# Strided attention ahead of two MLP stages: scores, masks and row maxima taken for two units at a time

## What was changed

Units are taken in 28 pairs. The scores and masks of both units of a pair share two PSUM banks, two heads of each unit to a bank, and pairs alternate between banks 2, 3 and 4, 5. One mask matmul serves both units where they have the same mask. One maximum on VectorE and one scaling on GpSimd serve a pair. At step m TensorE does the scores of pair m+1, the transposes of unit 2m, the values of unit 2m-1, the q and k transposes of two units six ahead, the transposes of unit 2m+1 and the values of unit 2m. The loops of all four engines are written out for all pairs. The transposing and copying of probabilities, the values and the normalising are still done one unit at a time, in banks 6 and 7.

```diff
+PAIRS = NU // 2
 QKB = 7
 VB = 7
-LEAD = 4
+LEAD = 6
...
-        scales = c("scales", [P, HL])
-        raw_max = c("raw_max", [P, 2, HL])
-        neg_max = c("neg_max", [P, 2, HL])
+        scales = c("scales", [P, 2 * HL])
+        raw_max = c("raw_max", [P, 2, 2 * HL])
+        neg_max = c("neg_max", [P, 2, 2 * HL])
...
+        def score_bank(n, half):
+
+            return 2 + 2 * (n // 2 % 2) + half
+
+
+        def score_no(n, ch):
+
...
-            def scale_max(j, n):
-                _, _, nq, _, _ = unit(j)
-                r = j % 2
-                pool.wait_ge(raw_max_ready, n + 1)
-                if not (isinstance(n, int) and n < 2):
-
-                    pool.wait_ge(probs_ready, n - 1)
+            def scale_max(m):
+                _, _, nq, _, _ = unit(2 * m % UNITS)
+                r = m % 2
+                pool.wait_ge(raw_max_ready, m + 1)
+                if m >= 2:
+
+                    pool.wait_ge(probs_ready, 2 * m - 2)
                 pool.tensor_tensor(neg_max[0:nq, r, :], raw_max[0:nq, r, :], scales[0:nq, :], ALU.mult)\
                     .then_inc(max_ready, 1)
 
-            def attn_step(b, n, j, more=True):
-
-                if more:
-                    scale_max((j + 2) % UNITS, n + 2)
-                store(b if j else b - 1, (j - 1) % UNITS, n - 1)
-
             pool.wait_ge(scales_set, 1)
-            scale_max(0, 0)
-            scale_max(1, 1)
-            scale_max(2, 2)
-            with pool.Fori(0, B - 1) as b:
-                for j in range(1, UNITS + 1):
-                    attn_step(b + j // UNITS, b * UNITS + j, j % UNITS)
-            for n in range((B - 1) * UNITS + 1, NU):
-                attn_step(B - 1, n, n % UNITS, more=n + 2 < NU)
+            scale_max(0)
+            for m in range(PAIRS):
+                if m + 1 < PAIRS:
+                    scale_max(m + 1)
+                for n in (2 * m - 1, 2 * m):
+                    if n >= 0:
+                        store(n // UNITS, n % UNITS, n)
...
-            def copy_qkT(j, w, first=False):
-
+            def copy_qkT(w):
+                j = w % UNITS
                 local, t, nq, _, _ = unit(j)
                 act.wait_ge(qkT_ready, w + 1)
-                if not first:
-
-                    act.wait_ge(scores_ready, w - QSB + 1)
+                if w >= QSB:
+
+                    act.wait_ge(scores_ready, (w - QSB) // 2 + 1)
                 src = ps[:, j % 2, 0:4 * nq].rearrange("p (c s) -> p c s", c=4)
                 dst = qk_local[:, :, t * QT:(t + 1) * QT] if local else qk_class[:, t % QSB, :, :]
                 act.activation(dst, src, ACT.Copy).then_inc(qkT_copied, 1)
 
-            def exps(j, n, first=False):
-                _, _, nq, nk, _ = unit(j)
-                act.wait_ge(max_ready, n + 1)
-                if not first:
+            def exps(n):
+                _, _, nq, nk, _ = unit(n % UNITS)
+                act.wait_ge(max_ready, n // 2 + 1)
+                if n >= 2:
 
                     act.wait_ge(probsT_ready, n - 1)
                 for ch in range(HL):
-                    at = ch % 2 * 2 * P
-                    last = act.activation(probs[0:nq, j % 2, ch, 0:nk],
-                                          ps[0:nq, 2 + 2 * (j % 2) + ch // 2, at:at + nk], ACT.Exp,
-                                          bias=neg_max[0:nq, j % 2, ch:ch + 1], scale=SCALE)
+                    no = score_no(n, ch)
+                    at = no % HL * P
+                    last = act.activation(probs[0:nq, n % 2, ch, 0:nk], ps[0:nq, score_bank(n, ch // 2), at:at + nk],
+                                          ACT.Exp, bias=neg_max[0:nq, n // 2 % 2, no:no + 1], scale=SCALE)
                 last.then_inc(probs_ready, 1)
 
-            def attn_step(n, j, more=True, tile=True):
-                if more:
-                    exps((j + 1) % UNITS, n + 1, first=isinstance(n, int) and n == 0)
-                if tile:
-                    copy_qkT((j + LEAD) % UNITS, n + LEAD, first=isinstance(n, int) and n + LEAD < QSB)
-
-            for w in range(LEAD):
-                copy_qkT(w, w, first=True)
-            exps(0, 0, first=True)
-            for j in range(2):
-                attn_step(j, j)
-            with act.Fori(0, B - 1) as b:
-                for j in range(2, UNITS + 2):
-                    attn_step(b * UNITS + j, j % UNITS)
-            for n in range((B - 1) * UNITS + 2, NU):
-                attn_step(n, n % UNITS, more=n + 1 < NU, tile=n + LEAD < NU)
+            for w in range(4):
+                copy_qkT(w)
+            for n in range(2):
+                exps(n)
+            for m in range(PAIRS):
+                for w in (2 * m + 4, 2 * m + 5):
+                    if w < NU:
+                        copy_qkT(w)
+                for n in (2 * m + 2, 2 * m + 3):
+                    if n < NU:
+                        exps(n)
...
-            def row_max(j, n):
-                _, _, nq, nk, _ = unit(j)
-                r = j % 2
-                dve.wait_ge(scores_ready, n + 1)
-                if not (isinstance(n, int) and n < 2):
-
-                    dve.wait_ge(max_ready, n - 1)
-                src = ps[0:nq, 2 + 2 * r:4 + 2 * r, :].rearrange("p b (c n) -> p (b c) n", c=2)[:, :, 0:nk]
+            def row_max(m):
+                _, _, nq, nk, _ = unit(2 * m % UNITS)
+                r = m % 2
+                dve.wait_ge(scores_ready, m + 1)
+                if m >= 2:
+
+                    dve.wait_ge(max_ready, m - 1)
+                src = ps[0:nq, 2 + 2 * r:4 + 2 * r, :].rearrange("p b (c n) -> p (b c) n", c=4)[:, :, 0:nk]
                 dve.tensor_reduce(raw_max[0:nq, r, :], src, AX.X, ALU.max, negate=True).then_inc(raw_max_ready, 1)
...
-            def attn_step(n, j, b_off=None, more=True):
-                if more:
-                    row_max((j + 2) % UNITS, n + 2)
-                copy_probsT(j, n)
-                if not (isinstance(n, int) and n == 0):
-                    normalise(b_off, (j - 1) % UNITS, n - 1)
-
...
-            row_max(0, 0)
-            row_max(1, 1)
-            for n in range(XO + 1):
-                attn_step(n, n)
-            with dve.Fori(0, B - 1) as b:
-                for j in range(XO + 1, UNITS + XO + 1):
-                    attn_step(b * UNITS + j, j % UNITS, b_off=b + (j - 1) // UNITS)
-            for n in range((B - 1) * UNITS + XO + 1, NU):
-                attn_step(n, n % UNITS, b_off=B - 1, more=n + 2 < NU)
-
-                if n == NU - 3:
+            row_max(0)
+            for m in range(PAIRS):
+                if m + 1 < PAIRS:
+                    row_max(m + 1)
+                for n in (2 * m, 2 * m + 1):
+                    copy_probsT(n % UNITS, n)
+                    if n:
+                        normalise((n - 1) // UNITS if n > XO else None, (n - 1) % UNITS, n - 1)
+
+                if m == PAIRS - 2:
...
-            def scores(j, n):
-                local, t, nq, nk, mask = unit(j)
-
-                pe.wait_ge(qkT_copied, n + (2 if local and t == 0 else 1))
-                if not (isinstance(n, int) and n < 2):
-
-                    pe.wait_ge(probs_ready, n - 1)
+            def scores(m):
+                units = [(n, n % UNITS) for n in (2 * m, 2 * m + 1)]
+                _, _, nq, nk, _ = unit(units[0][1])
+                masks = [unit(j)[4] for _, j in units]
+
+                pe.wait_ge(qkT_copied, 2 * m + 2)
+                if m >= 2:
+
+                    pe.wait_ge(probs_ready, 2 * m - 2)
                 for half in range(2):
-                    both = ps[0:nq, 2 + 2 * (j % 2) + half, :].rearrange("p (c n) -> p c n", c=2)[:, :, 0:nk]
-                    mm_(both, ident_b[:, 0:nq], mask[:, 0:nk].unsqueeze(1).to_broadcast([P, 2, nk]),
-                        start=True, stop=False)
-                for ch in range(HL):
-                    half, pair = ch // 2, ch % 2
-                    rows = slice(half * DH, (half + 1) * DH)
-                    if local:
-                        qs = qk_local[rows, pair, t * QT:(t + 1) * QT]
-                        ks = qk_local[rows, 2 + pair, key0(t):key0(t) + P]
+                    heads = ps[0:nq, score_bank(2 * m, half), :].rearrange("p (c n) -> p c n", c=HL)[:, :, 0:nk]
+                    if masks[0] is masks[1]:
+                        mm_(heads, ident_b[:, 0:nq], masks[0][:, 0:nk].unsqueeze(1).to_broadcast([P, HL, nk]),
+                            start=True, stop=False)
                     else:
-                        qs, ks = (qk_class[rows, t % QSB, at, :] for at in (pair, 2 + pair))
-                    last = mm_(ps[0:nq, 2 + 2 * (j % 2) + half, pair * 2 * P:pair * 2 * P + nk], qs, ks,
-                               start=False, stop=pair == 1)
+                        for i in range(2):
+                            mm_(heads[:, 2 * i:2 * i + 2, :], ident_b[:, 0:nq],
+                                masks[i][:, 0:nk].unsqueeze(1).to_broadcast([P, 2, nk]), start=i == 0, stop=False)
```

(55 more changed lines are left out.)

## What the kernel has to compute

```python
B, H, S, D = q.shape                      # 4, 8, 576, 64, float32
rel = pos[:, None] - pos[None, :]
mask_local = (rel >= 0) & (rel < 32)
mask_strided = (rel >= 0) & (pos[None, :] % 32 == pos[:, None] % 32)
scores = np.matmul(q, k.transpose(0, 1, 3, 2)) / np.sqrt(D)
scores = np.where(mask of the head, scores, -1e9)   # heads 0-3 local, 4-7 strided
scores = scores - np.max(scores, axis=-1, keepdims=True)
attn = np.exp(scores)
attn = attn / (np.sum(attn, axis=-1, keepdims=True) + 1e-09)
x = (attn @ v), rows (b, s), columns (h, d)         # 2304 x 512
x = moe(x)     # one of 8 experts for each row: relu(x @ w1[e]) @ w2[e], times two gates
out = (silu(n(x) @ w_gate) * (n(x) @ w_val)) @ w_out   # n: RMS norm with gain rms_g
```

## Baseline

| what | value |
|---|---|
| median of 3 runs | 940.4 us (939.29 to 940.76) |
| the profiled execution | 940.01 us, its span 938.4 us |
| PE busy over the span | 915.7 us (98%) |
| DVE busy over the span | 454.1 us (48%) |
| window 80 to 100 us, of 20 us: PE, DVE, ACT, POOL busy | 19.42, 16.36, 13.40, 7.47 us |
| granted TensorE clock in that window | 1.00 |
| chain that ended last, share of PE | 95% |

### Profiler output for the unedited kernel

How to read it: one execution, slowest core, us unless ns; L and a number is a source line. 1 busy time by engine, 2 the same in 40 slices (tenths; PEclk the granted TensorE clock), 3 DMA queues, 4 the chain that set the end, 5 groups by cost and what they waited for, 6 DMA issues and landing times.

```text
span 938.4 us, 16792 instructions
## 1 busy us (share of the span) xinstructions
PE 915.7 (98%) x5593; PEld 802.8 (86%) x5594; DVE 454.1 (48%) x756; ACT 326.2 (35%) x765; POOL 284.6 (30%) x310
## 2 busy tenths in 40 slices
PE   9999995999999999999999999999999999999998
PEld 6888872888888888888889999999999999999997
DVE  5888868855517366464074332323333333333223
ACT  5666671444444443444332212212122112121111
POOL 2333353368667577774210000100010011001000
PEclk9999996999999999999999999999999999999999
DMA  7777773666436266455040000100010001000000
GB/s 167 184 182 178 212 271 104 211 192 212 134 134 224 90 211 196 141 157 166 14 146 1 23 23 1 41 16 11 23 34 11 22 22 45 0 0 21 13 1 34
DMA packets 94070, 90.77 MB, mean 97 GB/s; under 512 B 65712, under 2 KB 66160, under 8 KB 94032
## 3 DMA queue, kind: packets, MB, share of 16 engines
q1 hardware_dynamic: 82480, 63.75, 22.8%
q0 software_dynamic: 7808, 19.96, 6.5%
q10 hardware_dynamic: 3744, 6.58, 1.9%
HBM read 74.24 MB, written 16.02 MB: 96 GB/s over the span
## 4 chain that ended last, share of the span: by engine, by line
PE 95%; DVE 2%; ACT 1%; POOL 1%; issue 1%; ACTq 0%; DVEq 0%
PE ps L1621 32%; PE ps L1639 16%; PE ps L1539 15%; PE ps L1520 14%; PE ps L1381 4%; PE ps L1359 3%; PE ps L1369 2%; PE ps L1551 2%; PE ps L1335 2%; PE ps L1493 1%; PE ps L1349 1%; PE ps L1437 1%; PE ps L1425 1%; PE ps L1323 1%; PE ps L1598 1%
## 5 line engine op out<-in xcount | busy, mean ns | idle before, releaser
L1621 PE MATMUL ps<-n_t,arena 128*128 (+1 forms) x1728 | 312.8, 335 | 0.0
L1621 PEld LDWEIGHTS ps<-n_t,arena 128*128 128x128 f32 x1728 | 303.4, 188 | 6.1
L1639 PE MATMUL ps<-arena,u_split 128*128 128x512 f32 x648 | 162.8, 395 | 0.9 <-DVE u_split L1258 0.9
L1539 PE MATMUL ps<-arena,h_t 128*128 x600 | 145.5, 396 | 1.6 <-DVE h_t L1289 1.1
L1520 PE MATMUL ps<-arena,x_t 128*128 x600 | 144.4, 397 | 1.0 <-ACT x_t L825 1.0
L1639 PEld LDWEIGHTS ps<-arena,u_split 128*128 128x128 f32 x648 | 119.6, 188 | 23.5 <-ACT u_split L928 1.3
L1539 PEld LDWEIGHTS ps<-arena,h_t 128*128 128x128 f32 x600 | 110.4, 188 | 27.2 <-issue 5.1
L1520 PEld LDWEIGHTS ps<-arena,x_t 128*128 128x128 f32 x600 | 112.1, 190 | 23.9 <-issue 1.6
L1251 DVE TENSOR_TENSOR act_u<-act_u,ps 128x384 f32<-128x384 f32 x72 | 39.7, 552 | 178.2 <-ACT act_u L917 178.2
L1048 DVE CAST arena<-stage 128x2048 fp32r<-128x2048 f32 x39 | 67.2, 1724 | 112.1 <-PE ps L1539 109.4
L612 POOL TENSOR_TENSOR h_t<-h_raw_t,h_t 128x512 fp32r<-128x512 f32 x48 | 89.2, 1860 | 85.8 <-ACT h_raw_t L849 85.3
(11 more groups left out here) (191 smaller groups left out, 926.7 us busy)
## 6 DMA issues: line engine op xcount, KB each, us to landing
stage<-in_moe_w_dram SPq DMA_DIRECT2D x30, 1024.0 KB, 5.2
y_slots<-y_out ACTq DMA_DIRECT2D x25, 256.5 KB, 2.9
x_g<-x_rows SPq DMA_DIRECT2D x18, 256.0 KB, 6.3
v_local<-in_v_dram SPq DMA_DIRECT2D x24, 128.0 KB, 2.9
stage<-in_moe_w_gate_dram SPq DMA_DIRECT2D x3, 1024.0 KB, 5.0
stage<-in_moe_w_val_dram SPq DMA_DIRECT2D x3, 1024.0 KB, 5.0
stage<-in_moe_w_out_dram SPq DMA_DIRECT2D x3, 1024.0 KB, 5.0
qk_in<-in_q_dram SPq DMA_DIRECT2D x24, 96.0 KB
```

The lines of the kernel that those rows point to most:

```text
L1539: last = mm_(ps[:, 6, :], h_t[:, pa, cc, :], arena[:, bass.ds(off + col, 512)], start=cc == 0 and n == 0, stop=cc == KF - 1 and n == 2)
L1621: last = mm_(ps[:, 2 * n + j % 2, 0:MT], arena[:, col:col + P], rows, start=cc == 0 and i == 0, stop=cc == KD - 1 and i == 2)
L1639: last = mm_(ps[:, 4 + t, :], u_split[:, j % 2, pa, t * P:(t + 1) * P], arena[:, at + pb * CH:at + pb * CH + 512], start=j == 0 and i == 0 ...
```

## Forecast, written ahead of the run

The prediction took TensorE to bound the attention, with VectorE not far behind. Waits of 4.4 us in local and 2.1 us in class pairs, less 1.5 us given back, made +5.0 us: 945.5 us, between 939.5 and 951 us.

## Measured

Change in run time: +1.1%.

The changed kernel took 950.71 us (median of 4 runs, 950.52 to 951.88), the kernel before 940.09 us beside it; the ratio is 1.0114, with a 95% interval of 1.0097 to 1.0131. So it is slower by about 10.6 us. The profiled execution took 950.83 us, its span is 949.1 us.

What follows compares the result with a forecast made beforehand.

Steps and rivals of the forecast that it cites:

- the sum: Over the attention: 4.4 us for local pairs + 2.1 for class pairs - 1.5 given back = +5.0 us.
- The main cause: In each step, values of unit 2m wait for normalising of unit 2m-1, behind the pair's maximum and the copy of unit 2m.
- The length of the maximum: On VectorE, a pair's maximum grows by 0.53 us (local, 512 to 1024 elements) or 0.30 us (class).
- The delay: In a local pair, values of unit 2m can start 2.52 us after the scores end; TensorE has 2.15 us of work.
- the two hand-overs: Within a local pair's delay between scores and values: 0.11 us added to VectorE's 1.88 and 0.53 us.
- 0.13 us for a class pair: In the 16 class pairs, TensorE waits some 0.13 us each, 2.1 us in all, as their maximum grows less.
- the wait alone, 0.37 us: In each of 12 local pairs, TensorE waits about 0.37 us before the values of unit 2m, 4.4 us in all.
- takes little from it: On TensorE in the attention, the change takes little work away, since the columns of masks and scores stay the same.
- 1.5 us back for three waits at the starts of batches: At three batch starts, waits of 0.50 us for the second q and k tile's copy vanish, 1.5 us.
- The loops: Written-out loops bring next to nothing, as TensorE shows no gaps at its loops.
- The stages behind: Behind the attention, the stages are delayed one for one by the sum of +5.0 us.

## Review

### Why the prediction was right on the direction and low on the size

The prediction was 945.5 us, between 939.5 and 951 us; the measured 950.7 us lies at the upper edge. Slower was right, but the loss was 10.6 us where 5.1 were forecast. That the time still fell inside the range, by 0.3 us, is in part luck: the sum held neither of its two missing costs, the longer start and the lost overlap behind each wait.

**The main cause was named and holds.** The prediction said that the values of a pair's first unit now wait, in the same step, for a normalising that VectorE reaches only behind the pair's whole maximum and a copy. The profile shows 28 waits of the values for the normalising, 7.4 us in all, where the kernel before had two, 1.1 us. When each maximum read half as many keys and nothing else changed, the steps of the attention shrank by 6.7 us (116.71 to 110.00), and the kernel took 946.14 us. When all the work stayed and the maximum was only split around the normalising, they shrank by 4.1 us, and it took 945.68 us. So the main cause of the slower kernel is the place of the long maximum in VectorE's order, ahead of the normalising. Not all of the steps' loss is put down to it by these runs: with half the keys they were still 2.6 us longer than in the kernel before with the same lead of six.

**The length of the maximum was right.** From the 1.04 ns for each further element, 0.53 and 0.30 us more were forecast. The maxima took 1220 instead of 687 ns and 753 instead of 454 ns. The Trainium skill, VectorE: DVE Perf Modes, gives VectorE a clock of 0.96 GHz (Specifications) and one element a cycle for 32-bit operands in PSUM (Why PSUM operands drop a tier), and the measured (1220 - 687) / 512 = 1.04 ns agrees.

**The delay was right, too.** From the end of the scores to the values the prediction put 2.52 us in a local pair. The chain shows 49.63 - 47.05 = 2.58 us. The 0.11 us for the two hand-overs had no row behind it; in this pair they took 0.02 and 0.14 us. The forecast of 0.13 us for a class pair came without its working.

**What follows a wait was mis-sized.** The sum took the wait alone, 0.37 us, and went on at full pace. In an unbroken stream the matmuls overlap, and the values end 0.65 us (local) or 0.51 us (class) after the work ahead of them; behind a wait nothing overlaps, and the chain shows 0.86 and 0.70 us from their start to their end. That is about 0.2 us in each of 28 pairs, some 5.5 us, which no term held. TensorE's other wait, for the copy of unit 2m, up to 0.4 us in the steps, adds nothing to this: it lies inside the 2.58 us, which VectorE sets. In the third batch three local pairs took 85.68 - 71.07 = 14.61 us where six local units had taken 77.12 - 64.17 = 12.95 us: 0.55 us lost in each, not 0.37. The four class pairs behind them took 100.99 - 85.68 = 15.31 us, the eight class units 92.53 - 77.12 = 15.41 us. The latter hold the wait for the second tile's copy, which with what it delays cost 0.77 us, so a class pair lost 0.17 us where 0.13 was forecast. The whole batch lost 1.56 us; by the terms of the prediction it would have been 3 * 0.37 + 4 * 0.13 - 0.50 = 1.13 us.

**TensorE did get something back.** The prediction said that the change takes little from it. Masks and scores of a local pair took 0.43 + 1.14 = 1.57 us in the chain; those of two units had taken 2 * (0.22 + 0.62) = 1.68 us. That is 0.11 us a pair, some 3 us in all, which makes up for about half of the lost overlap.

**The lead gave a little more than was forecast, and as much was taken at the start.** The prediction booked 1.5 us back for three waits at the starts of batches. With a lead of six alone in the kernel before they vanished, and the steps shrank by 2.7 us, 0.7 of it work moved ahead. What the prediction put at nothing is the price: q and k of two more units are transposed before the first step, and their loads haven't landed. With the lead alone the first step came 2.5 us later and the kernel took 939.54 us, the same as before; in the changed kernel's trace it came 4.9 us later, some 1.7 us of which are a low clock in that execution. With these transposes moved back into the first step the changed kernel took 948.07 us.

**The loops were judged right.** Written out alone they gave 940.71 us, a ratio of 1.0003 (0.9992 to 1.0014).

**The stages behind were delayed one for one.** Behind the attention the span went on for 814.9 us, where it had been 815.8 us.

The account of the changed kernel's span: start +4.9, steps +6.7, rest -0.9, together +10.7 us. Into the start moved 1.8 us of work out of the steps (masks and scores of unit 3, 0.84 us, and two q and k transposes of 0.48), where it had taken 0.84 and two times 0.34 us. So the steps cost 8.2 us for equal work, where 5.0 were forecast. Of these, 0.5 us is a low clock in their last matmuls, where the last weighing took 1.00 us until the next work and before 0.54; the granted clock was 0.83 between 130 and 140 us. The other 3.1 us of the start, where nothing was forecast, are 1.55 us of idling for the loads and 1.7 us of low clock, less 0.17 us that TensorE had waited there before. With both parts undone at once (the transposes of the two units moved back, each maximum reading half as many keys) the kernel took 940.65 us, a ratio of 1.0017 (1.0005 to 1.0029).

### What to carry to other kernels

Joining two small instructions on one engine saves a little (two maxima of 687 ns became one of 1220 ns), but what stood between them in that engine's order now comes behind both, here 0.53 us later; compute when the next consumer's input is ready, and not only how busy the engines are. If TensorE has to wait briefly in every step, add to the wait the overlap that the following matmuls lose, here 0.2 us. Starting a pipeline deeper gives slack in the steps and costs start: count the loads that must land before the first step.

### What the runs showed of the hardware that was not expected

A short wait of TensorE costs more than the idle time that the profile shows for it. The 8 matmuls of a unit's values end 0.65 us (local) or 0.51 us (class) after the work ahead of them in an unbroken stream; behind a wait they end 0.86 or 0.70 us after their start, about 0.2 us more, since nothing ahead of them overlaps. In the changed kernel's stream the values that start at 52.37 us last 0.82 us, and the next work starts at 53.02 us, 0.17 us before their end. The ends of matmuls are modelled by the profile. The chain of the kernel before has the unbroken case (to be set beside the 0.86 us above):

```profile
14.79 0.65 PE ps L1381 x8
```

From VectorE's end to their start it was another 0.14 us.

In the changed kernel's start the granted clock was below full between 10 and 20 us, where TensorE had idled 0.28 and 1.27 us shortly before:

```profile
10.00:20.00 10.00, 7.57 (x56) 4.71 (x54) 2.69 (x4) 4.28 (x15) 0.40 (x2) 0.83 0.71 160
```

The mean of 0.83 mixes stretches at 2.4 and at 1.2 GHz. Seven warming matmuls took 2.61 us there and 1.68 us in the run whose first step didn't wait for those loads. When each maximum read half as many keys, the same loads were waited for, 0.49 and 1.18 us, the clock stayed at 1.00, and the same matmuls took 1.68 us:

```profile
12.22 0.55 PE L1327 MATMUL ps<-ident,qk_in 96*128 96x96 f32 x4 [1.18 <-DMA qk_in<-in_k_dram]
12.60 1.68 PE L1315 MATMUL ps<-ones 128*128 128x512 bf16 x7
```

So nearly the same idling went with a drop in one execution and with none in the other, and the drop makes the start of the changed kernel's trace 1.7 us longer than this one's. The Trainium skill, TensorE: Matmul & The Clock Gate (What's actually happening), has the clock set by how busy TensorE has been recently. The drop behind idling in the first trace fits this; what made the difference between the two executions no run here shows. How many of the changed kernel's other executions had the drop no trace shows.
